# Attention with one product, then three products by Strassen's algorithm, in chunks of 384 tokens

**Profiler page.** One profiled execution on the slowest core, in us unless ns is written; L12 is line 12 of the kernel. 1 busy time (PEld: TensorE's weight loads), 2 busy tenths in 40 slices (PEclk: granted clock), 3 DMA queues, 4 the chain that ended last, 5 costly groups with the idle time before them and its releaser, 6 DMA issues.

```text
span 1693.1 us, 23204 instructions
## 1 busy us (share of the span) xinstructions
PE 1631.1 (96%) x8352; PEld 1451.0 (86%) x8352; DVE 1075.3 (64%) x2150; ACT 848.5 (50%) x2057; POOL 143.1 (8%) x100
## 2 busy tenths in 40 slices
PE   4899999999999999999999989999999799999999
PEld 3678888888888888888888889999999699999999
DVE  7676655655655656554432666666676987777875
ACT  5566555555555555555545534443445434444442
POOL 1120000000000000000006330000006600000000
PEclk8899999999999999999999999999999999999999
DMA  5332111121121211101011334334437353444241
GB/s 165 112 124 62 52 45 61 44 68 36 38 74 36 74 38 61 41 14 38 1 50 46 112 135 145 112 131 149 143 106 280 113 168 97 137 159 136 94 145 38
DMA packets 96818, 155.65 MB, mean 92 GB/s; under 512 B 9152, under 2 KB 70592, under 8 KB 96192
## 3 DMA queue, kind: packets, MB, share of 16 engines
q1 hardware_dynamic: 96704, 154.18, 27.3%
HBM read 97.52 MB, written 56.62 MB: 91 GB/s over the span
## 4 chain that ended last, share of the span: by engine, by line
PE 88%; DVE 5%; ACT 3%; issue 2%; POOL 1%; DMA 1%; SPq 0%; DVEq 0%; ACTq 0%
PE y_ps L581 23%; PE h_ps L546 23%; PE h_ps L711 7%; PE y_ps L648 6%; PE y_ps L711 5%; PE h_ps L648 5%; PE b_ps L711 4%; PE a_ps L648 4%; PE a_ps L711 3%; PE b_ps L648 2%; PE b_ps L510 2%; DVE gf L1228 1%; PE a_ps L528 1%; PE a_ps L529 1%; PE h_ps L518 1%
## 5 line engine op out<-in xcount | busy, mean ns | idle before, releaser
L546 PE MATMUL h_ps<-x_hi,w 128*128 128x512 f32 x1152 | 394.4, 403 | 0.0
L581 PE MATMUL y_ps<-g_hi,w 128*128 128x512 f32 x1152 | 391.9, 401 | 0.8 <-DVE g_lo L1078 0.8
L546 PEld LDWEIGHTS h_ps<-x_hi,w 128*128 128x128 f32 x1152 | 217.4, 189 | 46.1
L581 PEld LDWEIGHTS y_ps<-g_hi,w 128*128 128x128 f32 x1152 | 216.3, 188 | 46.9 <-issue 2.2
L775 ACT ACTIVATE g_full<-h_ps,half_sb 128x512 f32<-128x512 f32 x144 | 99.1, 688 | 264.2 <-PE h_ps L546 264.1
L581 PE MATMUL y_ps<-g_lo,w 128*128 128x512 f32 x576 | 225.9, 392 | 0.0
L546 PE MATMUL h_ps<-x_lo,w 128*128 128x512 f32 x576 | 225.6, 392 | 0.0
L910 ACT ACTIVATE gf<-b 128x768 fp32r<-128x768 f32 x168 | 139.5, 846 | 146.9 <-DVE b L1220 57.1
L1072 DVE SCALAR_TENSOR_TENSOR g_full<-g_full,h_ps 128x512 f32<-128x512 f32 x144 | 99.0, 687 | 150.2 <-ACT g_full L778 150.2
L1228 DVE TENSOR_TENSOR gf<-b,gf 128x768 fp32r<-128x768 f32 x168 | 165.5, 1002 | 21.5 <-ACT gf L910 21.5
L1078 DVE TENSOR_TENSOR g_lo<-g_full,g_hi 128x512 fp32r<-128x512 f32 x144 | 100.8, 700 | 80.2 <-ACT g_hi L783 78.4
(11 more groups left out here) (154 smaller groups left out, 2752.7 us busy)
## 6 DMA issues: line engine op xcount, KB each, us to landing
g_dram<-g_st SPq DMA_DIRECT2D x192, 192.0 KB, 1.9
b<-g_dram SPq DMA_DIRECT2D x96, 384.0 KB, 4.3
k_raw<-k SPq DMA_DIRECT2D x32, 288.0 KB, 2.8
y_dram<-y_sb SPq DMA_DIRECT2D x36, 256.0 KB, 2.3
out<-o_st SPq DMA_DIRECT2D x48, 192.0 KB, 1.9
q_sb<-q SPq DMA_DIRECT2D x34, 256.0 KB, 3.1
v_raw<-v SPq DMA_DIRECT2D x32, 256.0 KB, 2.8
x_raw<-y_dram SPq DMA_DIRECT2D x20, 384.0 KB, 4.7
```

Source lines behind the costliest of these rows:

```text
L546: last = mm(h_ps[g % 2][:, :], w[:, j, cols], x[:, kt, :], start=n == 0, stop=n == 3 * KT - 1)
L581: last = mm(y_ps[m][:, :], lhsT, rhs, start=j == 0 and n == 0, stop=j == NF - 1 and n == 2)
```

**Old kernel.**

| what | us |
|---|---|
| time, median of 3 runs (1694.14 to 1696.09) | 1694.39 |
| the profiled execution: its own time | 1694.85 |
| its span, first to last instruction | 1693.1 |
| TensorE busy, matmuls | 1631.1 |
| TensorE weight loads | 1451.0 |
| VectorE busy | 1075.3 |
| ScalarE busy | 848.5 |
| GpSimd busy | 143.1 |
| first matmul of the first product (L546) starts at | 54.0 |
| first matmul of the third product (L648) starts at | 955.4 |
| first matmul of the fourth product (L711) starts at | 1325.0 |

**Reference program.**

```python
k_p = k.reshape(B, H, Sp, pool, D).mean(axis=3); v_p = v.reshape(B, H, Sp, pool, D).mean(axis=3)
scores = scale * np.matmul(q, k_p.transpose(0, 1, 3, 2))
scores = scores - np.max(scores, axis=-1, keepdims=True)
attn = np.exp(scores)
attn = attn / (np.sum(attn, axis=-1, keepdims=True) + 1e-09)
x = np.matmul(attn, v_p)             # then laid out as 4608 x 512
# first network
h = x @ w_in                         # 512 -> 2048
g = np.where(h >= 1, h, np.where(h <= -1, 0.0, (h + 1) ** 2 / 4))
x = g @ w_out                        # 2048 -> 512
# second network, with weights of its own
r = np.maximum(x @ w_in, 0.0)
out = (r * r) @ w_out
```

**Patch.** The chunks are of 384 tokens (12 of them, 192 slots), and there are four phases. In the first, a slot makes one tile of the first product alone (12 matmuls of 384 columns); its activation goes to DRAM. One pair of heads for 384 queries, three tiles, is done in every four slots: one maximum, one subtraction, one exponential and one sum over all three tiles, where before each tile and head had its own. The pooling of values, and the spreading of keys and values by head, move from VectorE to GpSimd. GpSimd also makes the sums of weight blocks for the three Strassen products and stores them in DRAM. Before the first slots, the parts of the first three tiles that need only the pairs so far are made between the pairs (`first_hidden`). The second phase makes the first network's output by the function that the kernel before had for the fourth product; the third and fourth phases are the second network, as before, with their weight sums read from DRAM and the low parts of the weights made on VectorE, where GpSimd made them. The memory and bank layout are new throughout. The core of the diff (the functions that read and write memory, and those that stayed alike, are left out):

```diff
-    assert N == 512 and KT == HP == NT == 4 and NF == 16 and NC == B + 1 and KEYS == MAIN + REST
+    assert H == 384 and KT == HP == 4 and NF == 16 and B == 8 and KEYS == MAIN + REST
+    UNITS = 28
+    ALL = SUPERS * UNITS
+    SUMS = 3 * JP
+    QRING, KRAW, VRAW, KRING, HRING, GST = 4, 4, 2, 8, 3, 4
+    XRING, GRING, OUTS = 11, 7, 5
...
+        h_ps, s_ps, tm_ps, tr_ps, o_ps = bank[0:3], bank[3:5], bank[5], bank[6], bank[7]
+        xb_ps, vb_ps = [bank[3], bank[4]], ([bank[5], bank[6]], [bank[1], bank[2]])
+        yb_ps = [bank[7], bank[0]]
+        xa_ps, ya_ps, va_ps = [bank[1], bank[7]], [bank[2], bank[5]], [bank[0], bank[6]]
...
+        @block.sync
+            def store_g(g):
+                c, j = divmod(g, NF)
+                sp.wait_ge(g_made, g + 1)
+                sp.dma_start(g_dram[0, c // 2, 2 * (j // JP) + c % 2, j % JP], g_st[g % GST][:, :])\
+                    .then_inc(g_out[g % GST], 16)
+            def load_sum(u):
+                if u:
+                    sp.wait_ge(su_made, 4 * u)
+                sp.dma_start(su_raw[:, :, :], (w_out1, w_in2, w_out2)[u // JP][u % JP]).then_inc(su_in, 16)
...
+        @block.gpsimd
+            def sums(u):
+                a11, a12, a22, a21 = (su_raw[:, n, :] for n in range(4))
+                s1, s2, s3, s4 = (su_s[:, n, :] for n in range(4))
+                pool.wait_ge(su_in, 16 * (u + 1))
+                if u:
+                    pool.wait_ge(su_out, 16 * u)
+                pool.tensor_tensor(s1, a21, a22, ALU.add).then_inc(su_made, 1)
+                pool.tensor_tensor(s3, a11, a21, ALU.subtract).then_inc(su_made, 1)
+                pool.wait_ge(su_made, 4 * u + 1)
+                pool.tensor_tensor(s2, s1, a11, ALU.subtract).then_inc(su_made, 1)
+                pool.wait_ge(su_made, 4 * u + 3)
+                pool.tensor_tensor(s4, a12, s2, ALU.subtract).then_inc(su_made, 1)
...
+        @block.tensor
+            def scores(a):
+                pe.wait_ge(q_in[a % QRING], 16 * (a // QRING + 1))
+                pe.wait_ge(k_ready, keys_of(a))
+                if a >= 2:
+                    pe.wait_ge(s_below, a - 1)
+                last = None
+                for t in range(NT):
+                    for n0, n1, m in pieces(a):
+                        m0, m1 = max(n0, t * P), min(n1, (t + 1) * P)
+                        if m0 < m1:
+                            last = mm(s_ps[a % 2][m0 - t * P:m1 - t * P, t * KEYS:(t + 1) * KEYS],
+                                      q_sb[a % QRING][:, m0:m1], kT[:, m % KRING, :], start=True, stop=True)
+                last.then_inc(s_full, 1)
+            def transposes(a):
+                pe.wait_ge(s_prob, a + 1)
+                if a:
+                    pe.wait_ge(p_ready, a)
+                for t in range(NT):
+                    cols = slice(t * P, (t + 1) * P)
+                    tr(tm_ps[:, cols], prob[a % 2][:, t, 0:MAIN], ident[:, :])
+                    last = tr(tr_ps[0:REST, cols], prob[a % 2][:, t, MAIN:KEYS], ident[:, :])
+                last.then_inc(t_full, 1)
+            def hidden_part(g, kt):
+                c, j = divmod(g, NF)
+                cols, hi, lo = slice(kt * P, (kt + 1) * P), x_hi[c % 2], x_lo[c % 2]
+                last = None
+                for n, (w, x) in enumerate(((wi_hi, hi), (wi_hi, lo), (wi_lo, hi))):
+                    last = mm(h_ps[g % HRING][:, 0:H], w[j][:, cols], x[:, kt, :],
+                              start=kt == 0 and n == 0, stop=kt == KT - 1 and n == 2)
+                if kt == KT - 1:
+                    last.then_inc(h_full, 1)
+            def hidden(g):
+                c, j = divmod(g, NF)
+                pe.wait_ge(g_made, g - HRING + 1)
+                if j == 0:
+                    pe.wait_ge(x_ready, HP * (c + 1))
+                if c == 0:
+                    pe.wait_ge(wi_ready, j + 1)
+                for kt in range(KT):
+                    hidden_part(g, kt)
+            def first_hidden(kt):
+                pe.wait_ge(x_ready, kt + 1)
+                for g in range(HRING):
+                    if kt == 0:
+                        pe.wait_ge(wi_ready, g + 1)
+                    hidden_part(g, kt)
+            def slot(g):
+                if g >= HRING:
+                    hidden(g)
+                a, t = pair_in(g), g % 4
+                if t == 0 and is_later(a):
+                    scores(a)
+                if t == 1 and is_later(a - 1):
+                    values(a - 1)
+                if t == 3 and is_later(a):
+                    transposes(a)
+            pe.wait_ge(ident_made, 2)
+            scores(0)
+            scores(1)
+            transposes(0)
+            scores(2)
+            values(0)
+            for a in range(1, HP):
+                transposes(a)
+                if a + 2 < HP:
+                    scores(a + 2)
+                first_hidden(a - 1)
+                values(a)
+            slot(-4)
+            first_hidden(HP - 1)
+            for g in range(-3, SLOTS):
+                slot(g)
...
+            def second_product(layer):
+                for n in range(layer * ALL, (layer + 1) * ALL, 2):
+                    for m in range(2):
+                        block_unit(n, m)
+                        block_unit(n + 1, m)
+            pe.wait_ge(g_made, SLOTS)
+            second_product(0)
+            pe.wait_ge(c12_taken, 2 * SUPERS)
+            pe.wait_ge(c21_taken, 2 * SUPERS)
+            for n in range(JPS):
+                pair(n)
+            pe.wait_ge(r11_made, JPS)
+            pe.wait_ge(c21_made, JPS - 1)
+            pe.wait_ge(c12_made, JPS - 1)
+            second_product(1)
...
+        @block.scalar
+            def exps(a):
+                act.wait_ge(s_below, a + 1)
+                probs = prob[a % 2][:, :, :]
+                copy(probs, probs, ACT.Exp, scale=Dh ** -0.5 / POOL).then_inc(s_exp, 1)
+            def probabilities(a):
+                act.wait_ge(t_full, a + 1)
+                if a:
+                    act.wait_ge(pv_full, a)
+                copy(pT_hi[:, :], tm_ps[:, 0:H], ACT.Copy)
+                for row in (0, 64):
+                    last = copy(pT_rest[row:row + REST, :], tr_ps[0:REST, 0:H], ACT.Copy)
+                last.then_inc(p_hi_ready, 1)
...
+        @block.vector
+            def below(a):
+                src = s_ps[a % 2][:, 0:NT * KEYS].rearrange("p (n k) -> p n k", k=G)
+                dve.wait_ge(s_full, a + 1)
+                if a:
+                    dve.wait_ge(s_below, a)
+                vec.tensor_reduce(top[:, :], src, AX_X, ALU.max).then_inc(s_top, 1)
+                dve.wait_ge(s_top, a + 1)
+                if a >= 2:
+                    dve.wait_ge(t_full, a - 1)
+                vec.tensor_tensor(by_head(prob[a % 2][:, :, :]), src,
+                                  top[:, :].unsqueeze(2).broadcast_to([P, 2 * NT, G]), ALU.subtract)\
+                    .then_inc(s_below, 1)
+            def normal(a):
+                probs = by_head(prob[a % 2][:, :, :])
+                dve.wait_ge(s_exp, a + 1)
+                if a:
+                    dve.wait_ge(s_eps, a)
+                vec.tensor_reduce(total[:, :], probs, AX_X, ALU.add).then_inc(s_total, 1)
+                dve.wait_ge(s_total, a + 1)
+                vec.tensor_scalar(total[:, :], total[:, :], 1e-9, None, ALU.add).then_inc(s_eps, 1)
+                dve.wait_ge(s_eps, a + 1)
+                if a:
+                    dve.wait_ge(s_prob, a)
+                vec.reciprocal(share[:, :], total[:, :]).then_inc(s_share, 1)
+                dve.wait_ge(s_share, a + 1)
+                vec.tensor_tensor(probs, probs, share[:, :].unsqueeze(2).broadcast_to([P, 2 * NT, G]), ALU.mult)\
+                    .then_inc(s_prob, 1)
+            def form_low(layer, f, i):
+                rows = slice(2 * i, 2 * i + 2)
+                dve.wait_ge(f_hi_ready, 28 * layer + 4 * f + i + 1)
+                vec.tensor_tensor(f_lo[layer][f][:, rows, :], f_raw[layer][f][:, rows, :],
+                                  f_hi[layer][f][:, rows, :].bitcast(F32), ALU.subtract).then_inc(f_ready, 1)
+            def w_low(p, part):
+                cols = (slice(0, 3), slice(3, 7))[part]
+                dve.wait_ge(w_hi_ready, 2 * p + part + 1)
+                vec.tensor_tensor(w_lo[p][:, cols, :], w_raw[p][:, cols, :], w_hi[p][:, cols, :].bitcast(F32),
+                                  ALU.subtract).then_inc(w_ready, 1)
+            def slot(g):
+                a, t = pair_in(g), g % 4
+                if t == 0 and is_later(a - 1):
+                    probabilities_low(a - 1)
+                if t == 1 and is_later(a):
+                    below(a)
+                if t == 2 and is_later(a - 1):
+                    tokens_low(a - 1)
+                if t == 2 and is_later(a):
+                    normal(a)
+                for m in keys_in(g):
+                    if m > 5:
+                        keys(m)
+                if g >= 0:
```

(147 more changed lines are left out.)

1751 lines of the change are left out of this document (688 added, 1063 removed).

**Predicted.** TensorE was taken to bound the kernel almost throughout. The terms summed as 1694.4 - 4 + 5 - 15 + 9 + 4 - 3 = 1690 us, range 1672 to 1710.

**Effect.** New time over old: 0.9878, so faster.

The kernel after takes 1673.61 us (median of 4 runs, 1672.54 to 1677.35), the kernel before in the same comparison 1694.83: a ratio of 0.9878, 95% interval 0.9861 to 0.9895, or 21 us less.

A forecast was written before the change was run, and what follows sets the result against it.

The forecast's parts named there:

- first network's two products: First two phases: first product grows 375.6 to 398.6 us, second shrinks 375.6 to 348.8; together only 4 us saved.
- attention on TensorE, with waits for the softmax: First phase: 132 overlapped tiles for 128 at about 1.13 us, +5 us; waits on the score-to-transpose chain, +9 us.
- beginning: Before the first slots: batched small operations and tile parts made between pairs bring 54 us near 39: -15 us.
- border between the two new phases: One more border between phases, costing about 4 us.
- second network, hidden product: Ahead of the old last border: weight loading there may save 3 us.
- The step that failed: TensorE's products: a 512-column matmul comes every 10.00 / 46 = 0.217 us, so both products save only 4 us.
- the slower case: First phase: slowed VectorE makes TensorE wait 0.7 us or more in 44 pairs, 31 us for 9: 1712 us; slower, 0.30.
- an effective start: Beginning of the kernel: expected near 39 us, where the beginning took 54 us before: -15 us.
- The last border: Old last border, TensorE busy 85.67 of 100 us: stays as it is, VectorE getting GpSimd's low parts at its busiest.

The follow-up runs named there:

- four such places, moved and not removed: Kernel after; first block loads spread, low weight parts at a pair's end, high parts moved, sixth pair of values copied later, fourth form first: 1650.10 us.

**Why the forecast was right in direction and near in time, and where its terms were not.**

I forecast 1690 us within 1672 to 1710; 1673.61 was measured, at the lower edge. The bound, TensorE's own time, was right. That the sum came as near as 16 us is in part luck: the gain of the products was put 31 us too low and the cost of attention and its waits 21 too high, while the gain of the beginning was put some 11 us too high and the costs of the new border and of the second network's hidden product together 32 too low. By the traces:

| term | forecast, us | by the traces, us |
|---|---|---|
| first network's two products | -4 | -34.7 |
| attention on TensorE, with waits for the softmax (+9 of the forecast) | +5 + 9 | about -7 |
| beginning | -15 | -3.5 |
| border between the two new phases | +4 | about +15 |
| old border to the second network | 0 | -3.5 |
| second network, hidden product | -3 | +18.5 |
| second network, output product | 0 | -5.4 |

**The main cause of the gain: one product less in eight on the first network's output.** 1728 matmuls of 512 columns at 0.2267 us, 391.7 us, become 2016 of 384 at 0.1733, 349.4 us: -42.3. The first product's go from 391.7 to 2304 x 0.1733 = 399.3: +7.6. Together -34.7 us, and the stretch up to the second network became 35.0 us shorter; what else changed in it cancels to within 1 us, as the table has it. That TensorE's matmuls are paid in full was tested: one product more in that phase, 288 matmuls, cost 49.0 us where 288 x 0.1733 is 49.9. The price of the 512-column matmul is read from the trace alone.

**The step that failed** is the price of a 512-column matmul. I took 0.217 us from 46 instructions in a window of 10 us and got -4 us for both products. The count of a window holds the instructions that only reach into it: the record of such a matmul lasts 0.40 us, and 10.40 / 0.2267 is 45.9. The chain in the same stretch shows groups of twelve that follow each other every 2.72 us, 0.2267. The 0.0093 us between the two prices, times 3456 matmuls, is 32 us. For 384 columns I had counted 578 in 100 us, where one more matters little, and 0.173 was right. I wrote that Strassen's eighth is nearly paid back by the narrower matmuls. In truth the eighth is 391.7 / 8 = 49.0 us, and the narrower matmuls pay back 7.6 of it on the first product and 6.7 on the second: at these two widths a matmul costs columns / 2.4 GHz and 13.3 ns, so 384 columns cost 0.1733 where three quarters of 0.2267 are 0.1700.

**Attention, +5 us forecast, and waits for its softmax, +9: together about -7.** The rise of 5 us came from the wrong price of a product. Four slots of the kernel after take 10.71 us on the average of 34 such groups (from 63.58 to 427.82 us), so a pair of heads costs TensorE 10.71 - 8.32 = 2.39 us, 0.80 a tile of queries. In the kernel before a slot with attention takes 6.32 us on the average of 82 (from 81.66 to 599.78 us), 0.88 a tile behind 24 x 0.2267 of products. That is 44 x 2.39 = 105 us against 128 x 0.88 = 112, waits within these stretches counted in. The 0.7 us for each pair of the slower case, 31 us, did not come: between 63.5 and 536 us TensorE waited 2.2 us for the scaled probabilities, and it was busy 98 to 100% from 100 to 500 us. The batched chain fits its two slots. GpSimd's weight sums cost nothing: with three quarters of them left out the kernel took 1674.2 us. What batching alone is worth was not tested.

**Beginning, -15 us forecast: about -3.5.** I set the first matmul of the first product, at 54.0 us, against an effective start, and these are two measures. The chains of the kernel before and after, each where four slots are done and the fifth tile of the hidden layer begins:

```profile
81.66 2.77 PE h_ps L546 x12
```

```profile
63.58 2.09 PE bank L631 x12
```

Before, 96 matmuls (21.8 us) and four tiles of attention (3.5) lie behind it, so the beginning costs 56.4 us; after, 48 matmuls (8.3) and one pair (2.4), so it costs 52.9. The small exponentials did go (each group of 16 took 2.54 us in all), but another chain of nearly the same length took their place: keys on VectorE, their spreading and the values on GpSimd, copies on ScalarE, each engine in its fixed order and waiting for the others. Neither taking GpSimd's low weight parts away (1674.1 us), nor leaving the first tiles' parts out of the gaps (1674.1 us), changed the time. Copying the sixth pair of values later on ScalarE let the rhythm start 4.6 us sooner, at 58.9 us, but with a granted clock of 0.56, at which twelve matmuls took 3.84 us in place of 2.09; the kernel gained 2.1 us. So that copy is one link, and which other would have to go is open.

**The new border, +4 us forecast: about 15.** Windows of TensorE (busy us, instructions, granted clock, DMA share, GB/s), of the kernel after and then with the first block loads issued one in a slot:

```profile
536.00:600.00 64.00, 53.93 (x283) 0.92 0.56 189
```

```profile
536.00:600.00 64.00, 60.04 (x341) 1.00 0.59 195
```

At 0.1733 us each, 64 us have room for 369 matmuls, so 86 are missing, 15 us. The fill of the new phase, which I had priced, is the smaller part: with the loads spread 28 are missing, 5 us. The larger part is SyncE: twelve loads issued in one slot stand ahead of the stores, a store took 8.8 us in place of 1.9, the ring of four activation tiles ran out, TensorE stood still for 4.7 us, and the granted clock in the next 10 us was 0.66. With one load in a slot the kernel took 1664.9 us, 8.7 less. At the old border to the second network TensorE had begun no product for 3.5 us (948.99 to 952.53) before the last group of the first network's output; the kernel after has no such wait there.

**The hidden product of the second network, -3 us forecast: +18.5.** I thought that with GpSimd's weight sums made beforehand it would gain. But the low parts of its weights went to VectorE, ahead of the sum u, an intermediate sum of Strassen's products that TensorE waits for, so a transfer that is needed two pairs later holds up the present one. The waits for u grew from 14.0 to 27.4 us. Counted in matmuls that are missing, 10 of the 18 us lie in the first 80 us of the phase and 4.5 in its last 68. With the low parts at the end of a pair the kernel took 1668.0 us, and with one weight form of the last phase loaded ahead of four block loads it took 1668.3, each 5 to 6 us less. With both, and the high parts on ScalarE moved as well, this stretch took 375.2 us in place of 388.1, so about 13 of the 18 us were such orders. The other 5 to 6 are open.

**The last border, no change forecast: 5.4 us better.** I expected VectorE, at its busiest, to lose what GpSimd's leaving gives. TensorE's waits for VectorE's results in the last phase fell from 12.5 to 7.3 us, nearly all of it, and its weight loads, which in the kernel before had waited 10.4 us there for GpSimd's low parts, do so no longer. Moving the 16 last low parts back to GpSimd made the kernel 7.5 us worse (1681.1 us): while GpSimd works on such a piece, VectorE's subtractions of two tiles in SBUF take 2.05 us in place of 0.95. In the kernel before they took 3.1 us beside GpSimd's pieces of double size. So VectorE pays 0.6 us for a piece that costs it 1.1 us when GpSimd makes it. The Trainium skill says this of the two engines ("SBUF — State Buffer", "SBUF: two separate sides"): they share a pair of ports that one instruction holds to its end while the other is blocked. The traces agree, 1.1 us longer beside pieces of 1.28 us.

**What to carry to other kernels.**

Read the price of a matmul from the distance between groups in the chain, not from a count in a short window: a 4% error on a term of 783 us, 32 us, was larger than the whole change of 21. Compare two beginnings by one measure, at the same slot and less the work that lies behind it. When a change moves bulk work (loads, splits) between engines with a fixed order, look at what stands behind it there: four such places, moved and not removed, were worth as much again as the whole change, 1650.1 us against 1673.6 and 1694.8. And work moved from VectorE to GpSimd is not off VectorE where VectorE's own operations read two tiles in SBUF.

**What the runs showed of the hardware that I had not expected.**

- A matmul has a floor of about 0.11 us here: 0.1117 at 192 columns, where 384 cost 0.1733 and 512 cost 0.2267, and 0.11 for transposes of 128 columns. Halving the width of 2016 matmuls cost 101 us. The Trainium skill gives columns / 1.2 GHz for a weight load ("TensorE: Matmul & The Clock Gate", "LDWEIGHTS (loading the stationary operand)"), an estimate of 0.107 us for 128 columns; the floor measured here agrees to 5%. That the load is the reason is not shown: the transposes with only 16 columns of weights keep the same 0.11 us.
- VectorE's subtraction of two SBUF tiles went from 0.95 to 2.05 us beside GpSimd, while its operations with one operand in PSUM were not held: the last step of the activation took 0.553 us on average between 100 and 500 us, both in the kernel after, where GpSimd was busy for 39 to 55 of each 100 us, and with three quarters of the weight sums left out.
- Twelve loads of 384 KB issued in a row made a following store land 8.76 us after its issue in place of 1.9.
- Time won by ending a wait of TensorE sooner was partly lost again to its clock, 2.0 of 4.6 us: in the run that started the rhythm 4.6 us sooner, the granted clock was 0.56 in the 6 us that followed a stretch in which TensorE was busy for 4.1 of 8 us.
